# Three operations of an mLSTM chunk moved between VectorE, ScalarE and GpSimd

## What was changed

The sum of squares of a chunk's rows becomes a Square with accumulation on ScalarE, the mean plus eps becomes a GpSimd operation ahead of the power that was there already, and the multiplication of the state C by its decay becomes a GpSimd operation. The waits follow the new owners.

```diff
--- before.py
+++ after.py
@@ -501,6 +501,10 @@
                     act.wait_ge(s_D_mm, BACK + 2 * n + half + 1)
                     act.wait_ge(s_pT, BACK + 2 * n + half - 1)
                     a.activation(dx[:, half], quad(A[2 * half]), ACT.Exp).then_inc(s_dx, 1)
+                elif what == "norm":
+                    act.wait_ge(s_xa, n + 1)
+                    act.wait_ge(s_rinv, n)
+                    a.activation(sq[:, :, :], xa[:, :, :], ACT.Square, accum_out=stat[:, 0:1]).then_inc(s_sq, 1)
                 elif what == "scale":
                     act.wait_ge(s_xn, BACK + n + 1)
                     a.copy(xn[:, g, DM:DUP], xn[:, g, DM - REM:DM]).then_inc(s_xn_dup, 1)
@@ -688,7 +692,6 @@
                     dve.wait_ge(s_inter_mm, BACK + n + 1)
                     dve.wait_ge(s_gx, BACK + t + 1)
                     vec.tensor_tensor(tmp[:, :, :], heads(A[1]), wide(gx[:, 0, g], P, H, DA), ALU.mult).then_inc(s_tmp, 1)
-                    vec.tensor_tensor(C[0:KP], C[0:KP], wide(gx[0:KP, 2, g], KP, H, DA), ALU.mult).then_inc(s_C_dec, 1)
                     dve.wait_ge(s_state_mm, BACK + n + 1)
                     dve.wait_ge(s_C_dec, n + 1)
                     for half in range(2):
@@ -712,11 +715,8 @@
                 elif what == "norm":
                     dve.wait_ge(s_rden, n + 1)
                     dve.wait_ge(s_xr, BACK + n + 1)
+                    dve.wait_ge(s_sq, n)
                     vec.scalar_tensor_tensor(xa[:, :, :], xr[:, :, :], 0.5, wide(den[:, 2, :], P, H, D), ALU.mult, ALU.mult).then_inc(s_xa, 1)
-                    dve.wait_ge(s_xa, n + 1)
-                    vec.scalar_tensor_tensor(sq[:, :, :], xa[:, :, :], 1.0, xa[:, :, :], ALU.mult, ALU.mult, accum_out=stat[:, 0:1]).then_inc(s_sq, 1)
-                    dve.wait_ge(s_sq, n + 1)
-                    vec.tensor_scalar(stat[:, 1:2], stat[:, 0:1], 1.0 / DM, EPS, ALU.mult, ALU.add).then_inc(s_ms, 1)
                 elif what == "scale":
                     dve.wait_ge(s_rinv, n + 1)
                     dve.wait_ge(s_consts_in, 16 * (2))
@@ -837,9 +837,16 @@
                     pool.wait_ge(s_gx, BACK + t + 1)
                     pool.wait_ge(s_state_mm, BACK + n)
                     gp.tensor_tensor(kw[:, :, 0:D], k_in[:, g, :, 0:D], wide(gx[:, 1, g], P, H, D), ALU.mult).then_inc(s_kw, 1)
+                elif what == "inter":
+                    pool.wait_ge(s_inter_mm, BACK + n + 1)
+                    pool.wait_ge(s_C, BACK + n)
+                    pool.wait_ge(s_gx, BACK + t + 1)
+                    gp.tensor_tensor(C[0:KP], C[0:KP], wide(gx[0:KP, 2, g], KP, H, DA), ALU.mult).then_inc(s_C_dec, 1)
                 elif what == "norm":
+                    pool.wait_ge(s_sq, n + 1)
+                    pool.wait_ge(s_xn, BACK + n)
+                    gp.tensor_scalar(stat[:, 1:2], stat[:, 0:1], 1.0 / DM, EPS, ALU.mult, ALU.add).then_inc(s_ms, 1)
                     pool.wait_ge(s_ms, n + 1)
-                    pool.wait_ge(s_xn, BACK + n)
                     gp.tensor_tensor(stat[:, 2:3], stat[:, 1:2], minus_half[:, :], ALU.pow).then_inc(s_rinv, 1)
 
             def split_w2(t, j):
```

## The program it belongs to

```python
for t in range(S):                       # attention, per batch and head
    m_new = np.maximum(f_gate[:, :, t] + m, i_gate[:, :, t])
    f_stab = np.exp(f_gate[:, :, t] + m - m_new)
    i_stab = np.exp(i_gate[:, :, t] - m_new)
    C = f_stab * C + i_stab * np.einsum('bhd,bhe->bhde', vt, kt)
    n = f_stab * n + i_stab * kt
    h_tilde = np.einsum('bhde,bhe->bhd', C, qt)
    denom = np.maximum(np.abs(np.einsum('bhd,bhd->bh', n, qt)), 1.0)
    y[:, :, t] = sigmoid(o_gate) * h_tilde / denom
# x: (1536, 320), tokens x (heads * head size)
rms = np.sqrt(np.mean(x * x, axis=-1, keepdims=True) + 1e-06)
xn = x / rms * rms_g
x2 = (silu(xn @ w_gate) * (xn @ w_val)) @ w_out          # d_ff 1536
h = x2 @ w_in                                            # d_ff 2048
y = (np.maximum(h, 0) + alpha * np.minimum(h, 0)) @ w_out2
```

## Where the time went without the edit

| | before |
|---|---|
| measured, median of 3 runs | 501.11 us |
| the profiled execution's span | 497.9 us |
| TensorE matmuls busy | 480.8 us (97%) |
| VectorE busy | 319.8 us (64%) |
| ScalarE busy | 212.6 us (43%) |
| GpSimd busy | 233.0 us (47%) |
| share of the chain that ended last: TensorE, VectorE, ScalarE, GpSimd | 81%, 11%, 2%, 1% |

### One profiled run, no edit

One profiled execution on the slowest core, in us unless ns is written; L12 is line 12 of the kernel. 1 busy time (PEld: TensorE's weight loads), 2 busy tenths in 40 slices (PEclk: granted clock), 3 DMA queues, 4 the chain that ended last, 5 costly groups with the idle time before them and its releaser, 6 DMA issues.

```text
span 497.9 us, 9124 instructions
## 1 busy us (share of the span) xinstructions
PE 480.8 (97%) x3161; PEld 462.6 (93%) x3161; DVE 319.8 (64%) x643; ACT 212.6 (43%) x508; POOL 233.0 (47%) x250
## 2 busy tenths in 40 slices
PE   5998989999999999999999999999999999999996
PEld 4887888999999999999999999999999999998996
DVE  7586896658887474448878556438879622237663
ACT  1442536346544423236645423234654422245652
POOL 3540758544657225143747324342765522235664
PEclk9999999999999999999999999999999999999999
DMA  7878432124434770002434490002352320004562
GB/s 117 171 134 165 127 95 69 45 63 84 133 84 120 117 114 2 2 0 68 132 95 95 117 163 3 1 2 58 91 124 80 89 67 0 1 0 116 140 128 98
DMA packets 80729, 41.23 MB, mean 83 GB/s; under 512 B 51548, under 2 KB 80684, under 8 KB 80684
## 3 DMA queue, kind: packets, MB, share of 16 engines
q1 hardware_dynamic: 80540, 40.49, 36.7%
q10 hardware_dynamic: 144, 0.16, 0.1%
HBM read 38.67 MB, written 1.97 MB: 82 GB/s over the span
## 4 chain that ended last, share of the span: by engine, by line
PE 81%; DVE 11%; issue 3%; ACT 2%; POOL 1%; ACTq 0%; POOLq 0%; DVEq 0%
PE bank L990 40%; PE bank L1003 16%; PE bank L1006 8%; PE bank L954 4%; PE bank L942 3%; PE bank L918 2%; PE bank L895 2%; PE bank L949 2%; PE bank L960 1%; DVE xn L724 1%; PE bank L932 1%; DVE win L733 1%; PE bank L933 1%; DVE u L763 1%; PE bank L1042 1%
## 5 line engine op out<-in xcount | busy, mean ns | idle before, releaser
L857 POOL TENSOR_TENSOR hidT<-hid,hidT 128x384 fp32r<-128x384 f32 x112 | 118.6, 1059 | 218.2 <-ACT hidT L516 217.5
L516 ACT CAST hidT<-hid 128x384 fp32r<-128x384 f32 x112 | 57.5, 513 | 129.9 <-DVE hid L746 93.7
L990 PE MATMUL bank<-x2T,win 128*128 128x384 f32 x512 | 100.3, 339 | 1.2 <-ACT x2T L561 0.8
L990 PEld LDWEIGHTS bank<-x2T,win 128*128 128x128 f32 x512 | 87.6, 188 | 2.9 <-DVE win L733 1.3
L740 DVE SCALAR_TENSOR_TENSOR u<-th,bank 128x384 f32<-128x384 f32 x48 | 26.6, 554 | 90.7 <-ACT th L541 90.6
L990 PE MATMUL bank<-xT,wg 128*128 128x384 f32 x384 | 75.2, 338 | 1.8 <-DVE u L740 1.8
L990 PE MATMUL bank<-xT,wv 128*128 128x384 f32 x384 | 76.1, 341 | 0.0
L990 PEld LDWEIGHTS bank<-xT,wg 128*128 128x128 f32 x384 | 65.9, 188 | 3.0 <-issue 2.0
L990 PEld LDWEIGHTS bank<-xT,wv 128*128 128x128 f32 x384 | 66.3, 188 | 1.2 <-DVE hid L746 0.3
L1003 PE MATMUL bank<-w,hidT 128*128 128x320 f32 x360 | 63.3, 311 | 0.6 <-POOL w L849 0.6
L763 DVE TENSOR_SCALAR u<-bank,alpha_sb 128x384 f32<-128x384 f32 x64 | 39.4, 616 | 32.9 <-PE bank L990 32.7
(11 more groups left out here) (133 smaller groups left out, 646.8 us busy)
## 6 DMA issues: line engine op xcount, KB each, us to landing
shared<-in_moe_w_out SPq DMA_DIRECT2D x38, 320.0 KB, 5.3
shared<-in_moe_w_in SPq DMA_DIRECT2D x34, 256.0 KB
shared<-in_moe_w_in SPq DMA_DIRECT2D x34, 128.0 KB
q_in<-in_q SPq DMA_DIRECT2D x12, 160.0 KB, 4.2
k_in<-in_k SPq DMA_DIRECT2D x12, 160.0 KB, 4.7
v_in<-in_v SPq DMA_DIRECT2D x12, 160.0 KB, 4.5
o_in<-in_o_gate SPq DMA_DIRECT2D x12, 160.0 KB, 4.3
shared<-in_moe_w_gate SPq DMA_DIRECT2D x6, 256.0 KB
```

Source lines behind the costliest of these rows:

```text
L516: a.copy(hidT[:, i % NH, 0], hid[:, i % 2]).then_inc(s_hid_hi, 1)
L857: gp.tensor_tensor(hidT[:, i % NH, 1], hid[:, i % 2], hidT[:, i % NH, 0].bitcast(F32), ALU.subtract).then_inc(s_hid_lo, 1)
L990: last = te.matmul(dst, w[:, blk, col:col + P], x[:, part, xb, :], start=(n == 0), stop=(n == len(terms) - 1))
```

## A guess before measuring

The prediction took TensorE to bound the kernel from the second tile on, so only the opening counted: +0.3 (last normalisation), +0.4 (Exp's wait) and -0.2 (decay), summed to +0.5 us, or 501.6 us, range 499.9 to 503.8.

## Timing with the edit

The edit hardly moved the run time (+0.26%).

| | before | after |
|---|---|---|
| measured, median of 20 runs each | 500.48 us | 502.24 us |
| lowest and highest | 499.46, 502.08 | 500.3, 503.29 |
| the profiled execution: its own time, its span | span 497.9 | 500.7, span 498.9 |
| busy: TensorE, VectorE, ScalarE, GpSimd | 480.8, 319.8, 212.6, 233.0 | 480.1, 302.5, 218.5, 244.1 |

The medians are 1.76 us apart and the means 1.38 us. The ratio to before on record is 1.0026, with a 95% interval of 1.0016 to 1.0037: the kernel is slower by 0.8 to 1.9 us. VectorE lost 17.3 us of work, ScalarE got 5.9 and GpSimd 11.1.

The account below looks back on a forecast made before the run.

Parts of the forecast that it names:

- The opening is where it is lost: Opening, first three chunks without MLP work behind them: the only place where the change counts, +0.5 us in sum.
- The decay on GpSimd gains 0.2 us by running beside VectorE's work: Opening: the decay on GpSimd, about 0.72 us, runs beside tmp instead of behind it, -0.2 us.
- ScalarE's Exp would wait for the square sum, +0.4 us: Opening, chunk 2: ScalarE stands still before the Exp until the preceding rows are divided, +0.4 us on the scores.
- The last normalisation takes 0.3 us longer by three engines: Opening's last normalisation, square sum to scaling: 1.6 to 1.7 us after the change instead of 1.35, so +0.3.
- The later tiles count zero: From the second tile on, eleven twelfths of the work: TensorE bounds, so a lighter VectorE gives nothing; zero.
- Slower by over 0.5% through GpSimd's load in the later tiles: Steady stretches: GpSimd delays 0.3 us at nine chunks, opening loses 1.5 us: 505 us; chance of slower 0.18.

## Looking back

### Why the forecast time held, and which of its steps did not

The change cost time at the start and gave half of it back later. Loss: 2.14 us by the time the opening's last normalised rows reach TensorE (46.58 instead of 44.44 us). Gain: 1.09 us behind that. What is left in the profiles, 1.05 us, fits the measured ratio of 1.0026 (1.0016 to 1.0037, that is 0.8 to 1.9 us). The forecast said 501.6 us, slower by 0.5 and most likely within 0.5%; 502.24 us was measured, inside the range. The time came out nearer than the difference did, which was 1.4 to 1.8 us by means or medians: the forecast started from 501.11 us for the kernel before, whose median over 20 runs is 500.48. And the total held partly by luck, because two wrong steps cancel: a loss in the opening put at 0.5 us and a gain later put at nothing.

**The opening is where it is lost: right.** With the three moves in the opening alone nothing came back and the ratio was 1.0022 (1.0002 to 1.0042); with them in the later tiles alone it was 0.9979 (0.9961 to 0.9997). The 2.14 us are made of two parts of about 1 us: VectorE held up behind GpSimd, and ScalarE's Exp behind the square sum.

**The decay on GpSimd gains 0.2 us by running beside VectorE's work: wrong in this kernel, and the largest miss.** It was priced by GpSimd's own 0.72 us (measured: 0.74). With the decay alone moved it came out as forecast: the opening was 0.29 us shorter. With the normalisation moved too, the price fell on VectorE. Chunk 1's decay closed a gap in GpSimd's work, so that decay, the split of w_val and kw followed one another from 27.62 to 30.27 us, and a VectorE operation with two inputs in SBUF, 0.42 us alone, started 20 ns behind the first and ended at 30.55: 2.91 us. With that one decay put back on VectorE the opening was 1.05 us shorter; with GpSimd made to pause between decay and split the operation took 1.01 us; with 1.4 us more GpSimd work added to the row it took 4.27 us. In the change, with the pause and with the longer row it ended 0.28 us behind the last GpSimd operation that held it. The kernel before already showed the effect: VectorE's decay took 1.32 us beside a GpSimd operation and 0.49 alone. The forecast took the length of the GpSimd operation and no effect on VectorE. How much of the 1.05 us reaches the end is not shown: with that decay put back the time was 500.85 us, ratio 1.0004 (0.9989 to 1.0019), which cannot be told from the change.

The Trainium skill (SBUF — State Buffer, "Who interferes with whom") says that a VectorE instruction with two SBUF inputs contends with a GpSimd instruction that reads SBUF, through ports that only one of them can hold. Of VectorE's two-port modes the same section of the Trainium skill says that whoever issues first gets the ports for the whole instruction and the other fully blocks. The trace agrees that VectorE was blocked (2.91 us for 0.42 of work). But a hold for one GpSimd instruction gave 1.01 us, with the pause; the runs show more, a hold through three instructions in a row, or five.

**ScalarE's Exp would wait for the square sum, +0.4 us: right in kind, too small.** It is 1.01 us: the scores of chunk 2 are late by 2.10 where the steps ahead of them are late by 1.09, and with the normalisation alone moved they are late by 1.14 against 0.12. The forecast had 1.5 us from the rows of the kernel before, halved it on the ground that VectorE, rid of the decay, would reach xa earlier, and put 0.4 on the scores without saying how it gets there from the half. With the decay alone moved xa did start earlier, at 31.79 instead of 32.70. In the change it started at 33.78, for the reason above. A queue that works in order makes an early, unneeded operation (the square of chunk 1) delay a late, needed one (the Exp of chunk 2). With the squares behind the Exps the scores came 0.80 us earlier.

**The last normalisation takes 0.3 us longer by three engines: half of that.** From the start of the square sum to that of the scaling it is 1.51 us (44.19 to 45.70) instead of 1.35. The reading of the sum takes 0.19 us on ScalarE instead of 0.08 on VectorE, and the mean 0.19 on GpSimd instead of 0.15.

**The later tiles count zero: wrong.** TensorE was busy for 63.64 of 64.00 us there, and the forecast took the rest for nothing. But the waits of that missing half per cent came at the same place in each tile, at the third chunk's normalisation: GpSimd waited 0.62 us for VectorE's mean ahead of a weight split, VectorE's scaling beside the following GpSimd operation took 1.32 us instead of 0.55, ScalarE waited 1.48 us for it before it could cast the next weights, and TensorE got them 0.21 us late and without a head start. The moved normalisation loosened that: 0.4 us at each of the three places where it alone was moved, 0.3 with the decay moved too. The same was got, and more (0.48 at each), by only letting GpSimd do its power behind that split: 0.9982 (0.9965 to 0.9998). So a gain of this size at these places needs no engine relieved, only GpSimd's queue put in another order; and the decay's relief gave nothing, for with it alone the lag grew by 0.23 us at each of these places.

**Slower by over 0.5% through GpSimd's load in the later tiles: seen, but small.** GpSimd is busy for 38.10 instead of 35.75 of 64 us there. At each of the three third chunks, ahead of the gain, TensorE lost 0.18 us with the whole change, 0.17 with the decay alone and 0.08 with the normalisation alone: half a microsecond in all, where this way to a slower kernel had 0.3 us at each of nine chunks.

What stays open: why the row of three GpSimd operations let VectorE in after the first one with the decay alone moved (0.98 us), after the second with the squares behind the Exps (2.10), and never in four profiles with all three moves in the opening (2.91, 2.92, 2.91 and, lengthened, 4.27); VectorE started 50 ns behind GpSimd with the decay alone, and 10 to 20 ns behind it in the four. Likewise why VectorE's scaling at 111 us, 20 to 40 ns ahead of GpSimd's split, is let through in most profiles and held in three, at a price of 0.70 us. And why a repetition of the change measured 1.0006 (0.9993 to 1.002), which alone would not tell it from the kernel before.

The two fastest versions beat both kernels. With only the square sum and the mean moved, and only from the second tile on, it is 499.16 us, ratio 0.9963 (0.9947 to 0.9978). With eight more idle-time matmuls ahead of the opening's last transposes as well it is 498.5 us, ratio 0.9955 (0.9937 to 0.9972).

### What to carry to other kernels

Price an operation that goes to GpSimd by what it does to VectorE's two-input operations beside it: look whether it closes a gap in GpSimd's row of work, and count the whole row, not the one instruction. An in-order queue makes a moved operation wait for its input in front of everything behind it; place it behind the work that the critical engine needs, as moving one tiny power behind a weight split gave 1.4 us here and moving three operations cost 1.1. Where the bounding engine is 99% busy, read which waits make up the missing 1%: if they recur at one place in each tile, something can be had there. And before two single profiles are compared to 0.7 us, look at how far executions of one kernel lie apart.

### What the hardware showed that I had not expected

VectorE's 64x256 subtraction was held for 2.91 us through three GpSimd instructions without a gap (0.74, 1.28, 0.73 us) and for 4.27 us through five. Two operations that start 20 to 40 ns apart on VectorE and GpSimd were served in either order: 0.54 and 1.23 us, or 1.24 and 0.86. The Square on ScalarE needed no table load beside the one at the start (one of 1.28 us in the whole trace), took 0.47 us for 128x320 and 0.19 us for the reading of its sum, against 0.49 and 0.08 on VectorE. A GpSimd decay of 104x328 takes 0.74 us (0.49 on VectorE alone); on 128x1 the mean takes GpSimd 0.19 us and the power 0.55. And TensorE's granted clock fell to half for 3 us in some executions right behind a stretch of 2.4 us with 0.44 us of matmuls, at a cost of 1.5 us, while the profile of the kernel before has the same stretch and no fall.
